# Both score groups of an attention unit in one place of TensorE's queue

### Which function is being tuned?

```python
# x: (8, 8, 512, 64), state: (8, 8, 32, 64)
scores = scale * np.matmul(x, state.transpose(0, 1, 3, 2))
a = softmax(scores);   xread = np.matmul(a, state)
scores2 = scale * np.matmul(state, x.transpose(0, 1, 3, 2))
a2 = softmax(scores2); sread = np.matmul(a2, x)
y = np.concatenate([xread, sread], axis=2)      # rows = tokens and states
h = (y @ w1) * (y @ w2) @ w3 @ w_out            # d_model 512, d_ff 1024
h2 = h @ w_in
out = (h2 * np.clip(h2 + 3.0, 0.0, 6.0) / 6.0) @ w_out2
```

### Which lines change?

On TensorE, the place of step 0 now holds the scores of both groups, after the waits for both banks and for the unit's inputs; the place of step 1 is empty. Every other step, the other engines and the counts of the semaphores are as before.

```diff
+            def scores(u):
+
+                for g in range(G):
+                    if not (isinstance(u, int) and u == 0):
+                        pe.wait_ge(drained[g], used_before(u))
+                pe.wait_ge(scores_in, 5 * DMA * (u + 1))
+                for g in range(G):
                     for pair in range(2):
                         rows = slice(pair * D, (pair + 1) * D)
                         k = 2 * g + pair
-                        last = pe.matmul(bank[rows], stT[:, k, rows], xT[:, k, :],
+                        last = pe.matmul(att[rows, g, :], stT[:, k, rows], xT[:, k, :],
                                          start=True, stop=True)
-                elif kind in ("tscores", "texp"):
+                    last.then_inc(filled[g], 1)
+
+            def step(i, u):
+
+                kind, g = STEP[i]
+                bank = att[:, i % 2, :]
+                if kind == "scores":
+                    if g == 0:
+                        scores(u)
+                    return
+                pe.wait_ge(drained[i % 2], used_before(u) + i // 2)
+                if kind in ("tscores", "texp"):
```

More of the change, by code:

```diff
@@ L1222, in pieces @@
                             last.then_inc(signals[h2], 1)
+            def scores(u):
[4 more added lines that the diff above has]
+                for g in range(G):
+                    for pair in range(2):
+                        rows = slice(pair * D, (pair + 1) * D)
+                        k = 2 * g + pair
+                        last = pe.matmul(att[rows, g, :], stT[:, k, rows], xT[:, k, :],
+                                         start=True, stop=True)
+                    last.then_inc(filled[g], 1)
             def step(i, u):
@@ L1227, in step @@
                 bank = att[:, i % 2, :]
-                if not (isinstance(u, int) and u == 0 and i < 2):
-                    pe.wait_ge(drained[i % 2], used_before(u) + i // 2)
                 if kind == "scores":
                     if g == 0:
[L1232 to L1235, removed]
-                        last = pe.matmul(bank[rows], stT[:, k, rows], xT[:, k, :],
-                                         start=True, stop=True)
-                elif kind in ("tscores", "texp"):
+                        scores(u)
+                    return
+                pe.wait_ge(drained[i % 2], used_before(u) + i // 2)
+                if kind in ("tscores", "texp"):
                     if kind == "tscores":
```

### What does the profiler show before the change?

The page is one execution under the profiler, slowest core; times in us unless marked ns, Lnnn a source line. Parts: engine busy times, 40 slices in busy tenths (PEclk is TensorE's granted clock), DMA queues, the critical chain, the costliest instruction groups (busy, mean ns, idle before and its releaser), DMA issues.

```text
span 1258.1 us, 15917 instructions
## 1 busy us (share of the span) xinstructions
PE 1235.9 (98%) x5888; PEld 1005.1 (80%) x5888; DVE 661.1 (53%) x1098; ACT 468.3 (37%) x782; POOL 108.7 (9%) x167
## 2 busy tenths in 40 slices
PE   8969999999999999999999999999999999999998
PEld 5748777778778788988888888888888888888887
DVE  4637455465757664366545554446444565444333
ACT  6743434342432422244433443334333343333221
POOL 0000000024544641000000000000000000000000
PEclk9989999999999999999999999999999999999999
DMA  9864453535666532625543064440544504442043
GB/s 309 302 211 111 152 174 127 165 129 176 210 196 215 192 120 91 232 93 195 160 119 141 12 185 121 125 160 1 170 126 124 184 1 150 118 127 75 34 134 118
DMA packets 109860, 181.82 MB, mean 145 GB/s; under 512 B 12256, under 2 KB 38880, under 8 KB 107744
## 3 DMA queue, kind: packets, MB, share of 16 engines
q1 hardware_dynamic: 92192, 163.87, 40.7%
q10 hardware_dynamic: 17600, 17.04, 3.9%
HBM read 129.50 MB, written 51.38 MB: 144 GB/s over the span
## 4 chain that ended last, share of the span: by engine, by line
PE 94%; DMA 3%; DVE 1%; ACT 1%; SPq 1%; issue 0%; ACTq 0%; DVEq 0%
PE acc L1410 29%; PE acc L1299 15%; PE ab L1311 14%; PE ab L1403 14%; PE att L1403 10%; PE att L1254 2%; PE ab L1321 2%; PE ab L1500 2%; DMA raw_p<-in_w 2%; PE acc L1284 1%; PE att L1236 1%; PE att L1218 1%; PE att L1245 1%; DMA xT<-in_x_t 1%; PE att L1260 1%; PE ab L1218 0%
## 5 line engine op out<-in xcount | busy, mean ns | idle before, releaser
L1410 PE MATMUL acc<-wbig,mid 128*128 128x512 f32 x1632 | 391.5, 389 | 0.9 <-DVE mid L1112 0.9
L1410 PEld LDWEIGHTS acc<-wbig,mid 128*128 128x128 f32 x1632 | 305.2, 188 | 64.6 <-DVE mid L1112 1.9
L1299 PE MATMUL acc<-mid,wb 128*128 128x512 f32 (+1 forms) x864 | 200.4, 381 | 0.0
L1311 PE MATMUL ab<-at,sw 128*128 128x512 f32 x768 | 197.0, 400 | 0.0
L1403 PE MATMUL ab<-xc,ring 128*128 128x512 f32 x768 | 194.4, 389 | 0.9 <-ACT x2a L865 0.9
L1299 PEld LDWEIGHTS acc<-mid,wb 128*128 128x128 f32 x864 | 154.4, 188 | 30.7 <-issue 1.8
L1311 PEld LDWEIGHTS ab<-at,sw 128*128 128x128 f32 x768 | 140.4, 189 | 43.2 <-issue 15.8
L1403 PEld LDWEIGHTS ab<-xc,ring 128*128 128x128 f32 x768 | 143.9, 188 | 31.1 <-ACT x2a L865 1.3
L1403 PE MATMUL att<-xc,ring 128*128 128x512 f32 x576 | 146.1, 389 | 0.0
L1403 PEld LDWEIGHTS att<-xc,ring 128*128 128x128 f32 x576 | 108.1, 188 | 22.5
L1033 DVE TENSOR_TENSOR left<-left,ab 128x512 f32<-128x512 f32 (+1 forms) x72 | 47.4, 658 | 146.2 <-PE ab L1311 131.8
(11 more groups left out here) (118 smaller groups left out, 1216.0 us busy)
## 6 DMA issues: line engine op xcount, KB each, us to landing
ring<-combos SPq DMA_DIRECT2D x256, 256.0 KB, 2.7
combos<-comb_out SPq DMA_DIRECT2D x16, 1024.0 KB, 5.0
raw<-sw_scratch SPq DMA_DIRECT2D x58, 256.0 KB
sw_scratch<-stage_a ACTq DMA_DIRECT2D x39, 256.0 KB, 6.0
xT<-in_x_t SPq DMA_DIRECT2D x8, 1024.0 KB, 6.5
xR<-in_x SPq DMA_DIRECT2D x8, 1024.0 KB, 6.4
x_scratch<-ystage SPq DMA_DIRECT2D x8, 1024.0 KB, 8.4
out<-ystage SPq DMA_DIRECT2D x8, 1024.0 KB, 4.7
```

The costliest lines, as they stand in the source:

```text
L1299: last = pe.matmul(acc[:, o, 0:cols], w, r, start=m == 0 and i == 0, stop=m == MA - 1 and i == 2)
L1311: last = pe.matmul(bank, w, r, start=g == 0 and i == 0, stop=g == G - 1 and i == 2)
L1410: last = pe.matmul(acc[:, o, :], w, r, start=begin and nth == 0, stop=end and nth == 2)
```

### What were the times without the change?

| what | before |
|---|---|
| measured time, median of 3 | 1261.77 us |
| profiled execution, its own time | 1259.92 us |
| its span | 1258.1 us |
| TensorE busy | 1235.9 us, 98% |
| VectorE busy | 661.1 us, 53% |
| ScalarE busy | 468.3 us, 37% |
| share of TensorE in the chain that ended last | 94% |
| score matmuls, line 1236, `att<-xT,stT` | 64 instructions, median 643 ns |
| wide matmuls, line 1299, `acc<-mid,wb` | 864 instructions, mean 381 ns |
| granted TensorE clock | 0.996 |

### What was expected?

TensorE was taken as the bound, busy 98% of the span. Six units at full clock give 2.3 us; with unit 1 the sum is 2.7 (limits 2.3 to 3.4), giving 1259.1 us, range 1257.8 to 1261.0.

### Faster or slower?

New time over old: 0.9986, so close to no change.

The kernel with the change takes 1260.71 us in the median of 20 runs (1258.49 to 1263.23), the kernel before in the same runs 1262.28 us (1260.17 to 1264.57). The ratio is 0.9986, 95% interval 0.9979 to 0.9992: faster by 0.14%, some 1.8 us by the ratio (1.6 us between the medians), with 1.0 to 2.7 us in the interval. A second set on another occasion gave 0.9981 (0.9971 to 0.9990), or 2.4 us.

A forecast was written before the change was run, and what follows sets the result against it.

The forecast's parts named there:

- The price of a switch: TensorE's score matmuls: two groups apart cost 2.48 us, together 2.10, so one entry and exit fewer saves 0.38 us per unit.
- That it is the narrow form which costs: TensorE, around each score group: entering the narrow score form costs about 0.1 us, the six wide matmuls behind take 0.14 more.
- That the place doesn't matter: Copies, maxima and two drained-bank waits lie ahead of their need: last late piece copied by 202.7, scores start at 205.20.
- The slow stretch of unit 1: Behind unit 1's 9.02 us input wait, at about half pace: moving the second group there saves between 0.38 and twice that.
- Unit 0: Unit 0 lies before unit 1's wait for its inputs, which can swallow its saving.
- The loss that was thought possible: Unit 0's second score group, ahead of an earlier fold, delays unit 1's inputs some 3 us; end about 1262.3; slower: 0.04.

### Why was the prediction right?

The forecast was 1259.1 us, some 2.7 us less, with a range of 1257.8 to 1261.0. The kernel took 1260.71 us, 0.14% less than before, and in a second set of runs 1259.59 us, 0.19% less. The main cause is shown. A unit is one batch, whose eight heads are scored in two groups of four; in units 1 to 7 TensorE now enters and leaves the 64-column form of the score matmuls (the narrow form) once per unit and not twice, which shortens what follows the start of unit 1's scores from 1170.3 to 1167.6 us. The cost named was the right one, and the size came out below the forecast. The prediction gave the larger chance, 0.56, to more than 0.2% faster; both sets came out within 0.2%, to which it gave 0.40.

**The price of a switch: right.** It was read from the starts of the matmuls of before: a group costs the queue 1.24 us, a second group right behind the first would add 0.86, so one visit fewer saves 0.38 us per unit. Eight instructions together last 1.94 us where 1.08 + 0.86 = 1.94 was expected. The first transposes of unit 1, before and after the change, are these:

```profile
94.74 1.03 PE L1245 MATMUL att<-ident,sc 128*128 128x128 f32 x8
```

```profile
98.67 1.03 PE L1254 MATMUL att<-ident,sc 128*128 128x128 f32 x8
```

From there to the end of the span the kernel takes 1259.8 - 98.67 = 1161.13 us after and 1258.1 - 94.74 = 1163.36 before: 2.23 us for six units, 0.37 each. Five profiles of kernels in which units 1 to 7 have their groups together give 1161.10 to 1161.16 us for this stretch, and two in which they stand apart 1163.34 and 1163.36.

**That it is the narrow form which costs: shown.** With the same products in matmuls of 128 columns, the groups still apart, a group takes 1.74 us of the queue where its four instructions alone need 1.72, with no switch left to see, and the kernel took 1268.93 us in one run, against 1262.65 before. In 64 columns a group takes 1.24 us where two pairs side by side need 0.86. The number format is no rival: the matmuls of line 1218, whose operands have the same format as those of the wide matmuls and which use 64 rows of the array, also start 0.09 us after the queue is free (198.55 + 1.36 = 199.91) and leave the wide matmuls behind them 0.13 us late (1.65 against 1.52), in the kernel before:

```profile
198.55 1.52 PE L1311 MATMUL ab<-at,sw 128*128 128x512 f32 x6
200.00 0.97 PE L1218 MATMUL att<-wbig,st 64*128 64x512 f32 x6
200.90 1.65 PE L1311 MATMUL ab<-at,sw 128*128 128x512 f32 x6
```

The Trainium skill, in "TensorEngine Tiling (Array Packing)", Key Properties, states that a change of tiling mode drains TensorE while a change of tile within a mode does not. The trace agrees: wide to narrow and back costs 0.38 us, while inside the narrow mode, where the instructions alternate between the two halves of the columns, the pairs behind the first come every 0.43 us and nothing is added. A drain has no row of its own; what the rows show is that the weight loads stand still for 0.81 us on the way out.

**That the place doesn't matter: shown.** With both groups of units 1 to 7 at the second place and not at the first, the kernel took 1259.11 us (1262.65 before), and the stretch from unit 1's first transposes takes 1161.1 us, as with the change. The copies, maxima and bank waits had the slack that the prediction gave them: behind 100 us TensorE's waits on other engines are the same in all three profiles, 0.9 us on VectorE and 0.9 us on ScalarE, all of them behind 440 us.

**The slow stretch of unit 1: right in kind, its size not resolved.** Unit 1's scores start after a wait of 9 us, and TensorE runs slowly behind it. The saving there was put between 0.38 and twice that, and the forecast took the lower value; in the first profiles it was 0.42 us. From the end of the wait to the first transposes are 98.67 - 92.18 = 6.49 us after and 94.74 - 87.83 = 6.91 before. The granted clock shows why (stretch, its length and TensorE's busy time in us, granted clock, DMA share, GB/s), first before, then after, then in a second profile of the changed kernel:

```profile
87.83:89.73 1.90, 1.90 (x4) 0.50 0.09 13
89.73:92.24 2.51, 2.51 (x9) 0.59 0.25 95
92.24:94.74 2.50, 2.50 (x11) 1.00 0.26 102
```

```profile
92.18:95.79 3.61, 3.61 (x9) 0.51 0.15 35
95.79:98.67 2.88, 2.88 (x15) 1.00 0.26 102
```

```profile
90.66:94.27 3.61, 3.61 (x8) 0.50 0.15 40
94.27:97.54 3.27, 3.27 (x14) 0.86 0.26 103
```

Behind the wait the scores run at a granted clock of 0.50 (1.2 GHz), the wide matmuls of before at 0.59 on average (the prediction called both about half pace), and what follows at 1.00 (2.4 GHz). With the change all eight score instructions fall into the slow stretch, and the wide matmuls that stood in it before run behind it at full clock. The stretch changed its content, so little more than the ordinary saving was to be had. Its length varies between executions: the second profile still has 0.86 where the first has 1.00, and takes 6.88 us from wait to transposes, which leaves 0.03 us of the saving. Over all profiles the stretch takes 6.37 to 6.88 us with the groups together (four) and 6.91 and 7.33 us with them apart (two); the means differ by 0.55 us, within the predicted bounds, but the scatter is as large as the term.

**Unit 0: no saving shows, as forecast, but the runs can't exclude it.** With only unit 0's groups together the kernel took 1262.74 us against 1262.65, ratio 1.0001 (0.9991 to 1.0010), so 1.1 us faster to 1.3 us slower. Its 0.4 us lies ahead of TensorE's wait of 9 us for the inputs of unit 1, in an opening (0 to 85 us) that keeps the DMA engines busy at a share of 0.89.

**The loss that was thought possible: it doesn't show in the times.** It was that the inputs of unit 1 land some 3 us later because of the merged scores of unit 0, so that the kernel ends at about 1262.3 us (by its own sum 1259.1 + 3 = 1262.1). They did land 4.35 us later in the first profile. But in the five profiles whose unit 0 has its groups apart they land at 87.83, 88.61, 88.94, 89.95 and 90.21 us, 2.4 us apart, and in the three with the groups together at 89.83, 90.66 and 92.18. The second list lies later on average, by 1.8 us, with scatter as large and an overlap. The times decide against a loss of 3 us: timed side by side, the full change and the one that leaves unit 0 apart take 1259.59 and 1259.71 us, and unit 0 alone together takes 0.1 us more than before. What stays open is a cost under about 1 us, which these runs can't resolve.

**The size: too high for the first set of runs.** The median lies inside the range by only 0.3 us, and the forecast started from 1261.77 us, the median of three runs, where 20 runs of the same kernel gave 1262.28. The sum of 2.7 us stands at the far end of the interval of the first set (1.0 to 2.7 us), and within that of the second (1.3 to 3.7 us, middle 2.4). The traces give 2.65 us behind the opening in the first profile, with 0.4 us of scatter from the slow stretch. No experiment found a term that takes the missing 0.9 us back, so its cause stays open; the runs of one kernel lie 2 to 7 us apart from lowest to highest, about the size of the effect or more.

### What carries over to other kernels?

Where matmuls that use part of the array's columns stand between full ones, count how often TensorE changes between the two forms: here each visit costs 0.38 us beside its work, with four as with eight narrow instructions in it, so gather them into one visit. Widening them to avoid the switch was dearer (1.74 against 1.24 us a group): in the narrow form two instructions run side by side in 0.43 us, in full width each takes 0.43 us. And a gain of 0.2% in a kernel whose opening is load-bound is read best from the trace, from a point behind the opening's last wait to the end: there it agreed within 0.4 us between executions of the changed kernel, and from the end of the slow clock on within 0.1 us, while a single span had the faster kernel 1.7 us longer.

### What did the runs show of the hardware?

The 0.38 us of a visit to the narrow form divide so: 0.09 us before its first instruction starts, 0.05 us more for the first pair than for the others (0.48 against 0.43 from start to start), 0.10 us between the end of the last pair's place and the start of the wide matmul (1.01 - 0.48 - 0.43), and 0.14 us by which the wide matmuls run late. So about a third is paid on the way in and two thirds on the way out, where the weight loads stand still for 0.81 us. Visits to a form with 64 rows show the same marks, 0.09 us in and 0.13 us late; what they cost in all was not worked out.

Plain float32 matmuls of full width between matmuls in fp32r (the type that the kernel gives the operands of the wide products) cost no switch that shows: 1.74 us for four instructions of 0.43 us. The rows of before on which the forecast rested left open whether it was the format or the narrow form that cost, and the kernel with full-width scores told them apart.

The slow clock followed a wait of 5.0 us as well as one of 9: with the groups at the second place the scores behind the shorter wait take 3.61 us at a granted clock of 0.52, against 1.94 us at full clock.
